# The opening of a fused attention and expert kernel: other banks, other engines and another place for the second head's cluster choice

## What was changed

The first head's three groups of turned rows go to three PSUM banks instead of one, so that PE does not wait for ACT's copies between them, and the turned centroids go to a bank of their own. The first queries' transfer is issued by ScalarE's queue instead of SyncE's. The first head's chosen clusters are copied by two engines, the query part by ACT and the key part by DVE. The second head's choice (cluster_sums and own_cluster on DVE, tr_own on PE, copy_own_q on ACT) goes from ahead of the first turn into that turn, at the place where every later turn has it. The two copies of eye_gate go from DVE to ACT, one step of the centroids' norm stands ahead of the low part of the queries, the wait of GpSimd for one_ready is 2 instead of 4, and the counts of keep_on are changed.

```diff
@@ -353,15 +353,23 @@
 
             return isinstance(n, int) and n == 1
 
+        def is_first(n):
+
+            return isinstance(n, int) and n == 0
+
         def tr_bank(n, c):
 
             if is_second(n):
                 return (ps_t[:, 0, :], ps_t[:, 1, :], ps_s[1][:, 0, :])[c]
+            if is_first(n):
+                return (ps_m[:], ps_o[:], ps_s[0][:, 1, :])[c]
             return ps_m[:]
 
         def cl_bank(n):
 
             return ps_o if is_second(n) else ps_m
+
+        cen_ps = ps_s[1][:, 1, 0:P]
 
         block = ctx.enter_context(nc.Block())
 
@@ -370,7 +378,6 @@
         def _(sp):
             sp.dma_start(qkv[1][0][:], q_in[1][0, 0]).then_inc(first_in[0], 16)
             sp.dma_start(cen[:], centroids.rearrange("h c d -> (h c) d")).then_inc(small_in, 16)
-            sp.dma_start(qkv[0][0][:], q_in[0][0, 0]).then_inc(first_in[1], 16)
             sp.dma_start(qkv[1][1][:], q_in[1][1, 0]).then_inc(second_in[0], 16)
             sp.dma_start(qkv[0][1][:], q_in[0][1, 0]).then_inc(second_in[1], 16)
             sp.dma_start(qkv[2][0][:], q_in[2][0, 0]).then_inc(qkv_in[0], 16)
@@ -584,7 +591,7 @@
             pool.wait_ge(rows_split, 2)
             split_second(0, k_rows, qkv[1])
             split_second(1, q_rows, qkv[0])
-            pool.wait_ge(one_ready, 4)
+            pool.wait_ge(one_ready, 2)
             split_first_values()
             split_second_values()
             split_head(1, 0)
@@ -682,6 +689,7 @@
         @block.scalar
         def _(act):
             s = nc.scalar
+            s.dma_start(qkv[0][0][:], q_in[0][0, 0]).then_inc(first_in[1], 16)
             act.wait_ge(zeros_done, 1)
             s.activation(cen_s[:, 7:8], cen_s[:, 6:7], ACT.Sqrt).then_inc(cen_sqrt, 1)
             act.wait_ge(first_in[0], 16)
@@ -764,8 +772,6 @@
                 hi_half(now, 4, 1)
                 hi_half(now, 5, 0)
                 opening = is_second(later[0])
-                if opening:
-                    copy_own_q(later)
                 exp_tile(soon, 0)
                 if not opening:
                     copy_tr(later, 0)
@@ -786,8 +792,7 @@
                 hi_half(soon, 2, 1)
                 exp_tile(soon, 4)
                 take_oT(now, 1)
-                if not opening:
-                    copy_own_q(later)
+                copy_own_q(later)
                 hi_half(soon, 3, 0)
                 copy_far_k(later)
                 hi_half(soon, 3, 1)
@@ -797,15 +802,19 @@
             copy_tr(first, 0)
             copy_tr(first, 1)
             act.wait_ge(cen_tr, 1)
-            s.copy(cenT[:, :, 0, :], ps_o[:, 0:P].rearrange("p (h c) -> p h c", c=C)).then_inc(cen_hi, 1)
+            s.copy(cenT[:, :, 0, :], cen_ps.rearrange("p (h c) -> p h c", c=C)).then_inc(cen_hi, 1)
             copy_tr(first, 2)
             second = near(0, 0, 1)
-            for c in range(3):
-                copy_tr(second, c)
+            copy_tr(second, 0)
+            act.wait_ge(const_ready, 10)
+            for a in range(2):
+                half = slice(a * D, (a + 1) * D)
+                s.copy(eye_gate[half, :, 0:D], spread(ident[half, half], 1, [D, H, D])).then_inc(eye_ready, 1)
+            copy_tr(second, 1)
+            copy_tr(second, 2)
             act.wait_ge(cen_sqrt, 2)
             s.activation(cen_s[:, 7:8], cen_s[:, 1:2], ACT.Exp, scale=-1.0).then_inc(cen_sqrt, 1)
             copy_own_q(first)
-            copy_far_k(first)
             for n in range(-1, 2):
                 turn(n // 2, n % 2)
             with act.Fori(1, H - 1) as h:
@@ -938,9 +947,9 @@
             dve.wait_ge(cen_sqrt, 2)
             clink(v_.tensor_scalar(cen_s[:, 2:3], cen_s[:, 1:2], 1e-30, None, ALU.max))
             clink(v_.reciprocal(cen_s[:, 3:4], cen_s[:, 2:3]))
-            first_low(1, q_rows, qkv[0])
             clink(v_.scalar_tensor_tensor(out=cen_s[:, 4:5], in0=cen_s[:, 0:1], scalar=cen_s[:, 3:4],
                                           in1=cen_s[:, 2:3], op0=ALU.mult, op1=ALU.add))
+            first_low(1, q_rows, qkv[0])
             clink(v_.tensor_scalar(cen_s[:, 5:6], cen_s[:, 4:5], 0.5, 1e-6, ALU.mult, ALU.add))
             clink(v_.reciprocal(cen_s[:, 6:7], cen_s[:, 5:6]))
             v_.tensor_scalar(cen2[:], spread(cen[:], 1, [P, 2, D]), cen_s[:, 6:7], None,
@@ -948,11 +957,8 @@
             dve.wait_ge(const_ready, 10)
             dve.wait_ge(zeros_done, 2)
             dve.wait_ge(cen_hi, 1)
-            v_.tensor_tensor(cenT[:, :, 1, :], ps_o[:, 0:P].rearrange("p (h c) -> p h c", c=C),
+            v_.tensor_tensor(cenT[:, :, 1, :], cen_ps.rearrange("p (h c) -> p h c", c=C),
                              cenT[:, :, 0, :].bitcast(F32), ALU.subtract).then_inc(cen_lo, 1)
-            for a in range(2):
-                half = slice(a * D, (a + 1) * D)
-                v_.tensor_copy(eye_gate[half, :, 0:D], spread(ident[half, half], 1, [D, H, D])).then_inc(eye_ready, 1)
 
             def mlink(ins, i):
                 ins.then_inc(mix_step, 1)
@@ -1042,9 +1048,8 @@
                 lo_half(soon, 1, 0)
                 lo_half(soon, 1, 1)
                 max_tile(soon, 4)
-                if not is_second(later[0]):
-                    cluster_sums(later)
-                    own_cluster(later)
+                cluster_sums(later)
+                own_cluster(later)
                 lo_half(soon, 2, 0)
                 lo_half(soon, 2, 1)
                 lo_half(soon, 3, 0)
@@ -1057,10 +1062,14 @@
                 lo_half(soon, 4, 1)
                 lo_half(soon, 5, 0)
 
-            first, second = near(0, 0, 0), near(0, 0, 1)
-            for at in (first, second):
-                cluster_sums(at)
-                own_cluster(at)
+            first = near(0, 0, 0)
+            cluster_sums(first)
+            own_cluster(first)
+            dve.wait_ge(own_full, 1)
+            for i in range(2):
+                src = ps_m[i * 32:i * 32 + C, 0:HC // 2]
+                v_.tensor_scalar(kcT[0][D:D + C, i * HC:(i + 1) * HC], src.bitcast(BF16), FAR, None,
+                                 ALU.mult).then_inc(own_copied, 1)
             max_tile(first, 0)
             for n in range(-1, 2):
                 turn(n // 2, n % 2)
@@ -1387,8 +1396,9 @@
                         at_least(pe, own_copied, 4 * n)
                 elif c == 1:
                     pe.wait_ge(rows_split, 3 * n + 2)
-                    pe.wait_ge(tr_copied, 4 * n + 1)
-                else:
+                    if not is_first(n):
+                        pe.wait_ge(tr_copied, 4 * n + 1)
+                elif not is_first(n):
                     pe.wait_ge(tr_copied, 4 * n + 3)
                     at_least(pe, x_done, 2 * n - 3)
                 for j in range(4):
@@ -1492,11 +1502,9 @@
                 opening = is_second(later[0])
                 if not opening:
                     tr_rows(later, 0)
-                if opening:
-                    tr_own(later)
                 scores(soon, 1)
                 if opening:
-                    keep_on(ps_o[:, 0:P], 16)
+                    keep_on(ps_m[:, 0:P], 20)
                 tr_probs(now, 5, 1)
                 tr_probs(soon, 0, 0)
                 if not opening:
@@ -1516,8 +1524,7 @@
                 tr_probs(soon, 2, 1)
                 values(now, 1, 0)
                 values(now, 1, 1)
-                if not opening:
-                    tr_own(later)
+                tr_own(later)
                 scores(soon, 5)
                 tr_probs(soon, 3, 0)
                 values(soon, 0, 0)
@@ -1531,13 +1538,12 @@
             pe.wait_ge(const_ready, 4)
             keep_on(gap, 16)
             tr_rows(first, 0)
-            keep_on(gap, 14)
+            keep_on(gap, 6)
             tr_rows(first, 1)
-            keep_on(gap, 9)
+            tr_rows(first, 2)
+            keep_on(gap, 2)
             pe.wait_ge(cen_rows, 1)
-            t_.transpose(ps_o[:, 0:P], cen2[:].rearrange("p a d -> p (a d)"), ident[:]).then_inc(cen_tr, 1)
-            keep_on(gap, 2)
-            tr_rows(first, 2)
+            t_.transpose(cen_ps, cen2[:].rearrange("p a d -> p (a d)"), ident[:]).then_inc(cen_tr, 1)
             tr_rows(second, 0)
             keep_on(gap, 6)
             pe.wait_ge(cen_lo, 1)
@@ -1547,7 +1553,7 @@
             keep_on(gap, 18)
             clusters(second)
             tr_own(first)
-            keep_on(gap, 26)
+            keep_on(gap, 16)
             scores(first, 0)
             for n in range(-1, 2):
                 if n == 0:
```

## The program it belongs to

```python
c_n = centroids / (np.linalg.norm(centroids, axis=-1, keepdims=True) + 1e-06)
q_assign = np.argmax(np.einsum('bhsd,hcd->bhsc', q_n, c_n), axis=-1)
k_assign = np.argmax(np.einsum('bhsd,hcd->bhsc', k_n, c_n), axis=-1)
mask = q_assign[:, :, :, None] == k_assign[:, :, None, :]
scores = np.where(mask, scale * np.matmul(q, k.transpose(0, 1, 3, 2)), -1000000000.0)
attn = softmax(scores)
x = _moe_ref(x=np.matmul(attn, v), ...)
return _moe2_ref(x=x, ...)
```

## Baseline

| what | value |
|---|---|
| time, median of 3 runs | 1016.18 us (1015.75 to 1016.54) |
| profiled execution, its own time | 1016.57 us |
| its span | 1014.8 us |
| PE busy | 997.9 us (98%) |
| DVE busy | 610.4 us (60%) |
| ACT busy | 445.0 us (44%) |
| POOL busy | 425.1 us (42%) |
| share of the chain that ended last | PE 93%, DVE 2%, ACT 2%, POOL 1%, issue 1% |

### Profiler output for the unedited kernel

The page is one execution under the profiler, slowest core; times in us unless marked ns, Lnnn a source line. Parts: engine busy times, 40 slices in busy tenths (PEclk is TensorE's granted clock), DMA queues, the critical chain, the costliest instruction groups (busy, mean ns, idle before and its releaser), DMA issues.

```text
span 1014.8 us, 18284 instructions
## 1 busy us (share of the span) xinstructions
PE 997.9 (98%) x6650; PEld 920.8 (91%) x6650; DVE 610.4 (60%) x1355; ACT 445.0 (44%) x862; POOL 425.1 (42%) x349
## 2 busy tenths in 40 slices
PE   8999999999999999999999999999999999999997
PEld 7889999999988999999999889999889998899996
DVE  6788888888867455556044445554486554455543
ACT  6888888888830111113342323323343323333220
POOL 4423233232201111112456757556567765575552
PEclk9999999999999999999999999999999999999999
DMA  5232323223155555556722121121222321221201
GB/s 138 78 78 71 84 72 85 78 79 83 31 126 183 184 182 182 182 182 202 249 81 84 42 84 66 60 84 55 71 63 83 125 83 42 83 73 53 83 1 63
DMA packets 87313, 99.63 MB, mean 98 GB/s; under 512 B 18096, under 2 KB 57040, under 8 KB 87248
## 3 DMA queue, kind: packets, MB, share of 16 engines
q1 hardware_dynamic: 84960, 92.38, 30.1%
q0 software_dynamic: 2288, 6.36, 1.9%
HBM read 79.81 MB, written 6.32 MB: 85 GB/s over the span
## 4 chain that ended last, share of the span: by engine, by line
PE 93%; DVE 2%; ACT 2%; POOL 1%; issue 1%; DMA 0%; POOLq 0%; DVEq 0%
PE ps_y L1569 10%; PE ps_y L1570 10%; PE ps_y L1568 10%; PE ps_h L1595 8%; PE ps_y L1610 8%; PE ps_h L1570 7%; PE ps_h L1568 7%; PE ps_h L1569 7%; PE ps_t L1449 6%; PE ps_s L1436 4%; PE ps_o L1463 3%; PE ps_o L1464 3%; PE ps_s L1437 3%; PE ps_m L1483 2%; PE ps_m L1410 2%; PE ps_m L1396 1%
## 5 line engine op out<-in xcount | busy, mean ns | idle before, releaser
L625 POOL TENSOR_TENSOR w_lo<-w_sum,w_hi 128x1792 fp32r<-128x1792 f32 x32 | 129.8, 4078 | 62.3 <-ACT w_hi L830 62.3
L1570 PE MATMUL ps_y<-b_lo,h_hi 128*128 128x512 f32 x384 | 149.7, 390 | 0.0
L1569 PE MATMUL ps_y<-b_hi,h_lo 128*128 128x512 f32 x384 | 149.7, 390 | 0.0
L1568 PE MATMUL ps_y<-b_hi,h_hi 128*128 128x512 f32 x384 | 149.4, 389 | 0.0
L1358 DVE SCALAR_TENSOR_TENSOR Y<-ps_y,ids_all,Y 128x512 f32<-128x512 f32 x84 | 63.0, 750 | 134.9 <-PE ps_y L1570 134.9
L1568 PE MATMUL ps_h<-x_hi,w_hi 128*128 128x384 f32 x384 | 128.6, 335 | 0.0
L1570 PE MATMUL ps_h<-x_lo,w_hi 128*128 128x384 f32 x384 | 128.5, 335 | 0.0
L1569 PE MATMUL ps_h<-x_hi,w_lo 128*128 128x384 f32 x384 | 128.4, 334 | 0.0
L631 POOL TENSOR_TENSOR b_lo<-b_raw,b_hi 128x2048 fp32r<-128x2048 f32 x16 | 74.0, 4627 | 116.0 <-ACT b_hi L837 116.0
L1009 DVE TENSOR_TENSOR p_lo<-ps_t,p_hi 128x384 fp32r<-128x384 f32 x192 | 100.0, 548 | 27.1 <-ACT p_hi L750 25.6
L1000 DVE TENSOR_REDUCE neg_max<-ps_s 128x1 f32<-128x768 f32 x96 | 91.3, 951 | 14.1 <-PE ps_s L1437 13.6
(11 more groups left out here) (241 smaller groups left out, 2217.3 us busy)
## 6 DMA issues: line engine op xcount, KB each, us to landing
w_sum<-in_moe_w_dram SPq DMA_DIRECT2D x64, 256.0 KB, 3.2
b_raw<-in_moe_w_dram SPq DMA_DIRECT2D x16, 1024.0 KB, 5.2
raw_a<-in_moe_w_dram SPq DMA_DIRECT2D x8, 1024.0 KB, 5.5
raw_b<-in_moe_w_dram SPq DMA_DIRECT2D x8, 1024.0 KB, 8.0
odd_a<-in_moe_w_dram SPq DMA_DIRECT2D x8, 1024.0 KB, 6.8
odd_b<-in_moe_w_dram SPq DMA_DIRECT2D x8, 1024.0 KB, 7.8
khhT<-kqT SPq DMA_DIRECT2D x32, 192.0 KB, 3.2
raw_k<-in_k_dram SPq DMA_DIRECT2D x16, 192.0 KB, 2.4
```

The costliest lines, as they stand in the source:

```text
L625: g.tensor_tensor(w_lo[t][:], w_sum[t][:, 1:8], w_hi[t][:].bitcast(F32), ALU.subtract).then_inc(wlo_done[t], 1)
L1568: t_.matmul(dst, w_hi, x_hi, start=first, stop=False)
L1569: t_.matmul(dst, w_lo, x_hi, start=False, stop=False)
L1570: return t_.matmul(dst, w_hi, x_lo, start=False, stop=last)
```

## Timing with the edit

The kernel needs nearly the same time, 0.47% more.

The changed kernel takes 1019.59 us as the median of 7 executions (1019.09 to 1024.59), the kernel before 1015.91 us (7 executions). The ratio is 1.0047, with a 95% interval of 1.0035 to 1.0059: slower by 3.7 us between the medians and by 4.9 us between the means. The executions of the changed kernel lie in two groups, four at 1019.1 to 1019.6 us and three at 1021.1 to 1024.6; the profiled one is of the first group (1019.59 us, span 1017.8 against 1014.8).

A forecast was written before the change was run, and what follows sets the result against it. TensorE was taken as full over most of the span, with a chain through all engines bounding the opening and first turn. 1.9 us won, 2.8 lost, plus 0.6 for the clock, gave 1017.6 us, range 1015.6 to 1019.2.

The forecast's parts named there:

- The gain of the opening: Opening up to the first exponential: earlier second cluster products, faster copies and a moved copy together win about 1.9 us.
- Bringing the second cluster products forward: Opening, TensorE: separate banks and an earlier query transfer start the second cluster products about 0.7 us earlier.
- Two engines for the four copies: Opening, copies of the turned choice: two engines instead of ScalarE alone save about 1.0 us, two pieces of 0.49.
- The head's start of the first exponential: Opening, ScalarE: taking the second head's copy out from ahead of the first exponential saves another 0.2 us.
- The wait: First turn: the second choice queues behind VectorE's fifth maximum, so the sixth exponential comes 2.7 to 2.9 us later.
- The second idle stretch: First turn: TensorE stands idle for about 2 us near 24 us and again near 29.
- a second fall of the clock: After TensorE's new idle time: a loss of 1.2 us, about as likely as not, adding 0.6 us.
- the earlier queries: Opening: an earlier query transfer, with separate banks, helps bring the second cluster products forward by about 0.7 us.

## Looking back

### Why the prediction was right in its direction and wrong in its size

The prediction said slower by 1.4 us, 1017.6 us with a range to 1019.2. The median was 1019.59 us, 3.7 us over the kernel before.

**The main cause.** The second head's choice of clusters moved from a place where VectorE had nothing else to do into the first turn, where TensorE has nothing to do without it. TensorE waits 2.81 us for it, and behind that wait the granted clock falls to 0.50 (1.2 GHz). The stretch from the first scores to the point where TensorE waits some 1.67 us for GpSimd's rows of head 3, as it does in every kernel, grows from 33.74 to 38.82 us, by 5.1 us. The move alone, made in the kernel before, gave 38.79 us for that stretch and 1020.47 us in all, 4.1 over the kernel before. With the choice put back ahead of the first turn and the rest of the change kept, the stretch was 34.50 us, and six of ten executions took 1015.2 to 1016.4 us, as the kernel before does. In the profiled executions the sum closes: the opening wins 1.40 us (first scores at 14.95 for 16.35), the first turns lose 5.08, the rest wins 0.7, and the span grows by 3.0 us (1014.8 to 1017.8). The medians differ by 3.7 because the profiled execution of the kernel before took 1016.57 us, 0.66 over its median of 1015.91.

**The gain of the opening, predicted as 1.9 us, was 1.6.** Bringing the second cluster products forward was put at 0.7 us and gave 0.56. Two engines for the four copies were to save 1.0 us: from the end of the turned choice the copies took 1.98 us before (14.23 to 16.21) and 1.14 now (13.67 to 14.81), 0.84 saved. VectorE needs 0.56 us for a piece that took ScalarE 0.49. The head's start of the first exponential against the first scores was to gain 0.2 and gained 0.18 (2.16 to 1.98). This part of the reasoning stands.

**The wait, predicted as 2.7 to 2.9 us, was 2.83.** With 40 unread products in the wait the clock stayed at 1.00 from the first scores on, and the stretch took 36.4 us, in each of two kernels whose scores began at the upper rate. So 2.65 us of the 5.08 are the queueing behind the choice less the 0.18 won by the first exponential, 2.83 without that gain: as the prediction had laid it out engine by engine. The second idle stretch that it foresaw, near 29 us, did not come.

**The step that failed is the clock's.** The prediction allowed for a second fall of the clock at even chances and 1.2 us, 0.6 in the sum, with the price taken from the stretch of the kernel before behind the wait near 50 us. The clock fell in all four traces that left the first turn's wait open, and in the changed kernel it cost 2.4 us, the rest of the 5.08: it came where the sixth scores, the value products of head 0 and the next transposes are themselves the chain, ten products (four of scores, six of values) at 0.32 us each instead of 0.18, before ScalarE could go on. The term was mis-sized by 1.8 us. The price of a fallen clock depends on what TensorE does in it and on how long it lasts: with the first queries' transfer on SyncE again the fall was smaller (0.71 and 0.86 over 8 us, against 0.50 and 0.71), and filling the wait won 1.4 us there. The fall near 50 us, from which the price was read, is itself no fixture: it came in two of eleven traces, whose time from head 3's rows to the end was 964.7 and 965.1 us, against 962.7 to 964.0 in the nine others. The changed kernel's trace lacks it, which is probably where its 0.7 us there came from; but kernels with the choice in its old place lack it as well, so this looks like luck of the profiled executions and is not shown to be a gain of the change.

**A cost that the sum left out.** The change also cuts the unread products of the opening, since the separate banks shorten its waits (14 to 6 and 9 to none). The prediction gave this no term. TensorE begins at its lower rate, and with the cut it may stay there until 15 to 21 us. Twelve cluster products then take 2.72 us instead of 1.48, and the first scores come at 19.6 us instead of 15. With the first queries' transfer on SyncE again all four executions of the changed kernel were long (median 1023.98 us), and the traced one shows this. With 19 more unread products in the opening, and the later wait filled, it went, and the time was 1016.65 us, the kernel before's within the uncertainty; these two ran on different chips, on which the kernel before differs by 0.5 us. The cut alone, in the kernel before, cost 1.4 us (1017.80 against 1016.41 on the same chip), and its trace shows the 2.72 us. In the five traces with the fuller opening TensorE's rate rose between 5.9 and 9.2 us, in the six with the thinner one at 7.0, 8.5, 9.1, 15.3, 21.3 and 21.5.

For the changed kernel itself this is the likely source of its three executions at 1021.1 to 1024.6 us; its profiled execution is not one of them, but with the 19 products added the highest of ten was 1020.6, and the median 1018.90 us is the price of the choice's place with less of the opening's gain. Another way to lose time in the thin opening shows in the trace of the changed kernel with its wait filled: the clock rose at 7.0 us and fell again (0.66 from 9 to 14 us), and the first scores came 1.4 us later than without the filling. Which of the two the long executions had is not shown.

The Trainium skill, in "TensorE: Matmul & The Clock Gate", Part 1, says that TensorE starts at 1.2 GHz and that the number of products at that rate differs between executions of one kernel. The traces agree with the start: the first 16 unread products take 1.89 us in each of the nine kernels that begin with 16, and 18 such products later take 1.18 us in the kernel before. That one kernel differs between executions no trace shows directly, since each kernel has one; between kernels the rise came at about 7.3 us in the kernel before and at 21.5 in the one that took 1023.98 us.

**What was no clear cost.** The first queries' transfer on ScalarE's queue, alone in the kernel before, gave 1016.88 us against 1015.93, a ratio of 1.0007 (0.9998 to 1.0016). It brought the queries forward by 0.54 us and the keys back by 0.52. The prediction had counted the earlier queries towards the earlier second cluster products; alone, in its one trace, the transfer did not bring them (13.49 us for 12.49), and the first scores came 1.0 us later.

### What to carry to other kernels

Work taken out of a place where its engine is idle saves little there (0.2 us here); ask what the engine that waits for it will do at its new place, and count that wait together with the clock that TensorE loses behind it, priced by the products that then stand in the chain. Unread products that keep TensorE running are part of an opening's timing: when a change shortens the waits between them, their number cannot simply be cut to fit, and an opening has to be looked at over several executions, since one profile may show the lucky one. Cutting all traces at one common event made eleven kernels comparable part by part, which medians with two levels could not do.

### What the runs showed of the hardware

The clock column of a stretch can read 1.00 while TensorE runs at its lower level: the trace's record of the clock begins only with the first rise, as late as 21.5 us in one trace, and the column counts the time ahead of it as 1.00. Durations of equal products show it: in that trace the same score product took 0.52 us ahead of the rise, as at a granted clock of 0.50, and 0.34 after it. TensorE stayed at the lower level there through 11 us of unbroken work (busy 5.00 of 5.00 and 6.00 of 6.00 us in two stretches).

An idle stretch of 2.8 us in the first turn came with a fall of the clock, late in it or right behind it, in four of four traces; one of 1.65 to 1.68 us, ahead of head 3's rows, in two of eleven.

Moving one transfer from ScalarE's queue to SyncE's in the changed kernel, an edit without a clear effect in the kernel before, went with the change from three long executions of seven to four of four. The chip of the seven is not on record, so a difference between chips is not excluded; why the rise hangs on so little stays open.
